# Scaling q by its decay on GpSimd, summing carried and value products in PSUM, and loading expert 0's weights in chunks 1 and 2

### What is the reference?

```python
for t in range(S):
    m_new = np.maximum(f_gate[:, :, t] + m, i_gate[:, :, t])
    f_stab = np.exp(f_gate[:, :, t] + m - m_new)
    i_stab = np.exp(i_gate[:, :, t] - m_new)
    C = f_stab[..., None, None] * C + i_stab[..., None, None] * np.einsum('bhd,bhe->bhde', vt, kt)
    n = f_stab[..., None] * n + i_stab[..., None] * kt
    h_tilde = np.einsum('bhde,bhe->bhd', C, qt)
    denom = np.maximum(np.abs(np.einsum('bhd,bhd->bh', n, qt)[..., None]), 1.0)
    y[:, :, t] = o * h_tilde / denom
...
for e in range(E):                      # expert e of the tokens whose largest logit is e
    h = np.maximum(x[mask] @ w1[e], 0.0)
    out[mask] = gate_w[mask, None] * eom[mask, e, None] * (h @ w2[e])
...
return (sigmoid(x @ w_gate) * (x @ w_val)) @ w_out
```

### What does the change do?

GpSimd multiplies q (`qs`, the copy of q that only `carried` reads) by its decay before the carried product. The decay rows are written once to DRAM (`ecum_d`) and loaded for each unit of chunks 1 to 5 broadcast over the 40 partitions of a head (`load_scale`, three transfers, two buffers). The carried product then opens the accumulation in PSUM that the value products add to, in two banks used in turn; VectorE's `tmp` and `ysum` go, and its later steps read PSUM. Chunk 0 has no carried product any more. The tables hold wlog alone. Expert 0's raw weights are loaded while chunk 1's inputs are, and its high parts in chunk 2.

```diff
+def load_scale(eng, keep, ecum_d, c, b):
+    for j in range(SG):
+        ng = len(range(j, H, SG))
+        row = ecum_d[b:b + 1, j, bass.ds(c, 1), 0:ng * P].rearrange("b c n -> (b c) n")
+        eng.dma_start(keep.wq[b % 2][j * DH:(j + 1) * DH, 0:ng, :].rearrange("d g t -> d (g t)"),
+                      row.to_broadcast([DH, ng * P])).then_inc(keep.wq_in[b % 2], 16)
...
 sync, load_chunk:
                     load_src(sp, keep, c, b)
-                    sp.wait_ge(inter_done, c * B + (b + 1))
                     load_qk(sp, keep, kq_d, c, b)
-                    if raws and b < 3:
-                        load_raw(sp, keep, w1_d, w2_d, 0, 0, keep.raw_first, (b,))
+                    sp.wait_ge(qs_done, c * B + (b + 1 - B))
+                    lone(sp)
+                    load_scale(sp, keep, ecum_d, c, b)
...
 sync, before and in the loads of chunk 1:
+            sp.wait_ge(exp_tab, 2)
+            for b in range(B):
+                for g in range(NG):
+                    h = b * H + g * SG
+                    sp.dma_start(ecum_d[b, 0:HEADS[g], :, g * P:(g + 1) * P], ecum[h:h + HEADS[g], :].rearrange("h (c t) -> h c t", t=P)).then_inc(ecum_out, 16)
...
+                load_scale(sp, keep, ecum_d, 1, b)
+                if b < 3:
+                    load_raw(sp, keep, w1_d, w2_d, 0, 0, keep.raw_first, (b,))
...
 gpsimd, in cleared():
+                for j in range(2):
+                    nc.gpsimd.memset(keep.wq[j][:], 1.0).then_inc(wq_cleared, 1)
...
 gpsimd, in each unit after ks, before old (chunks 1 to 5):
+                        pool.wait_ge(qk_in[b], c * 64 + 64)
+                        lone(pool)
+                        pool.wait_ge(keep.wq_in[b % 2], c * 96 + (b // 2 * 48 - 48))
+                        lone(pool)
+                        nc.gpsimd.tensor_tensor(qs[b], qs[b], keep.wq[b % 2][:], ALU.mult).then_inc(qs_done, 1)
...
-            with pool.Fori(2, NC - 2) as c:
+            chunk(2, highs=True)
+            with pool.Fori(3, NC - 1) as c:
                 chunk(c)
-            chunk(NC - 2, highs=True)
...
 vector, in each unit:
-                nc.vector.tensor_tensor(tmp[:], inter, keep.tab[:, 0, ...], ALU.mult).then_inc(tmp_done, 1)
...
-                nc.vector.tensor_tensor(ysum[:], tmp[:], intra, ALU.add).then_inc(ysum_done, 1)
-                nc.vector.tensor_scalar(den[:], ysum[:, :, DH:V1], -1.0, 1.0, ALU.mult, ALU.max).then_inc(den_done, 1)
-                nc.vector.tensor_tensor(xo[:], ysum[:, :, 0:DH],
+                y = ysum[b % 2]
+                nc.vector.tensor_scalar(den[:], y[:, :, DH:V1], -1.0, 1.0, ALU.mult, ALU.max).then_inc(den_done, 1)
+                nc.vector.tensor_tensor(xo[:], y[:, :, 0:DH],
...
-                nc.vector.tensor_tensor(den[:], den[:], ysum[:, :, DH:V1], ALU.max).then_inc(den_done, 1)
+                nc.vector.tensor_tensor(den[:], den[:], y[:, :, DH:V1], ALU.max).then_inc(y_read, 1)
...
 tensor, carried:
-                pe.wait_ge(tmp_done, U + 1)
+                pe.wait_ge(y_read, U + 1)
+                pe.wait_ge(qs_done, U + (3 - B))
                 for g in range(NG):
                     w = HEADS[g]
-                    last = nc.tensor.matmul(inter[:, g * SG:g * SG + w, :], qs[b][0:w * DH, g, :], cst[b][0:w * DH, g, 0:w, :], start=True, stop=True)
-                last.then_inc(inter_done, 1)
+                    nc.tensor.matmul(ysum[b % 2][:, g * SG:g * SG + w, :], qs[b][0:w * DH, g, :], cst[b][0:w * DH, g, 0:w, :], start=(g == 0), stop=False)
...
 tensor, values:
-                    last = nc.tensor.matmul(intra[:, h, :], prb[j][:, hh, :], v1[b][:, h, :], start=True, stop=True)
+                    last = nc.tensor.matmul(ysum[b % 2][:, h, :], prb[j][:, hh, :], v1[b][:, h, :],
+                                            start=(first_chunk and h == 0), stop=(h == H - 1))
...
 tensor, unit:
-                if not end:
+                if not end and not (first_chunk and b < B - 1):
                     carried(*after(c, b))
```

More of the change, by code:

```diff
@@ L177, in load_cum, with attention @@
                       keep.rows[h0:h0 + H, bass.ds(c * P, P)].bitcast(F32)).then_inc(keep.cum_in[b], 16)
-def attention(nc, keep, ig_d, fg_d, o_d, wr_d, kq_d, kv_d, xs_d, w1_d, w2_d):
+def attention(nc, keep, ig_d, fg_d, o_d, wr_d, kq_d, kv_d, ecum_d, xs_d, w1_d, w2_d):
     with ExitStack() as stack:
@@ L214, in attention @@
         new = m.sb("new", [SR, NG, SG * V1])
-        tmp = m.sb("tmp", [P, H, V1])
-        ysum = m.sb("ysum", [P, H, V1])
         den = m.sb("den", [P, H, 1])
@@ L222, in attention @@
         slot = Slot(nc, keep.wt_at, 0)
-        ig, fg, mx, dec, cum, src, rst, wlog = (slot.sb(n, [BH, S]) for n in ("ig", "fg", "mx", "dec", "cum", "src", "rst", "wlog"))
+        ig, fg, mx, dec, cum, ecum, src, rst, wlog = (slot.sb(n, [BH, S]) for n in ("ig", "fg", "mx", "dec", "cum", "ecum", "src", "rst", "wlog"))
         key_of = slot.sb("key_of", [P, P])
@@ L235, in attention @@
         p_d = [m.ps(f"p_d{g}", [P, SG, P]) for g in range(2)]
-        p_y = m.ps("p_y", [P, 512])
-        p_i = m.ps("p_i", [P, 512])
+        p_y = [m.ps(f"p_y{j}", [P, 512]) for j in range(2)]
         p_u = m.ps("p_u", [P, 512])
         p_t = m.ps("p_t", [P, 512])
-        intra = p_y[:, 0:H * V1].rearrange("p (h v) -> p h v", v=V1)
-        inter = p_i[:, 0:H * V1].rearrange("p (h v) -> p h v", v=V1)
+        ysum = [p_y[j][:, 0:H * V1].rearrange("p (h v) -> p h v", v=V1) for j in range(2)]
         upd = p_u[0:SR, 0:NG * SG * V1].rearrange("p (g n) -> p g n", g=NG)
         p_lg = p_t[:, 400:400 + 2 * E]
-        p_tab0 = p_t[:, 0:2 * BH].rearrange("p (a h) -> p a h", a=2)
-        p_tabs = p_t[:, 0:2 * (NC - 1) * BH].rearrange("p (a c h) -> p a c h", a=2, h=BH)
-        p_dec = p_t[0:SR, 2 * (NC - 1) * BH:2 * (NC - 1) * BH + B * NG * NC].rearrange("p (u c) -> p u c", c=NC)
+        p_tab0 = p_t[:, 0:BH]
+        p_tabs = p_t[:, 0:(NC - 1) * BH].rearrange("p (c h) -> p c h", h=BH)
+        p_dec = p_t[0:SR, (NC - 1) * BH:(NC - 1) * BH + B * NG * NC].rearrange("p (u c) -> p u c", c=NC)
         p_rank = p_u[:, 384:384 + B * E].rearrange("p (b e) -> p b e", e=E)
@@ L258, in attention @@
         intra_done = m.sem("intra_done")
-        inter_done = m.sem("inter_done")
+        qs_done = m.sem("qs_done")
+        wq_cleared = m.sem("wq_cleared")
+        ecum_out = m.sem("ecum_out")
         upd_done = m.sem("upd_done")
-        tmp_done = m.sem("tmp_done")
         old_done = m.sem("old_done")
@@ L264, in attention @@
         state_done = m.sem("state_done")
-        ysum_done = m.sem("ysum_done")
+        y_read = m.sem("y_read")
         den_done = m.sem("den_done")
@@ L330, in _, with load_chunk @@
         def _(sp):
-            def load_chunk(c, raws=False):
+            def load_chunk(c):
                 for b in range(B):
@@ L371, in _ @@
                 load_src(sp, keep, 1, b)
+                if b == 0:
+                    sp.wait_ge(wq_cleared, 2)
+                    sp.wait_ge(ecum_out, 16 * B * NG)
+                sp.wait_ge(qs_done, b + 1)
+                load_scale(sp, keep, ecum_d, 1, b)
+                if b < 3:
+                    load_raw(sp, keep, w1_d, w2_d, 0, 0, keep.raw_first, (b,))
             sp.wait_ge(rows_ready, 6)
@@ L374, in _ @@
                 load_chunk(c)
-            load_chunk(NC - 2, raws=True)
+            load_chunk(NC - 2)
             load_chunk(NC - 1)
@@ L381, in _ @@
         def _(pool):
-            for sem, free in ((v1_done, 4), (ks_done, 4), (old_done, 1), (x_done, 1)):
+            for sem, free in ((v1_done, 4), (ks_done, 4), (qs_done, 2), (old_done, 1), (x_done, 1)):
                 pool.sem_inc(sem, free)
@@ L479, in chunk @@
                     nc.gpsimd.tensor_tensor(ks[b % 2][:, 0:H, :], kv[b][:, 0:H, :],
-                                            keep.tab[:, 1, bass.ds(c, 1), b * H:(b + 1) * H]
+                                            keep.tab[:, bass.ds(c, 1), b * H:(b + 1) * H]
                                             .rearrange("p c h -> p (c h)").rearrange("p (h o) -> p h o", o=1)
@@ L580, in stage_row, with key_exps, carry_exps @@
                 nc.scalar.copy(dst[:, DM:DX], x[:, KF * P:DM]).then_inc(rows_staged, 1)
-            def gate_exps(n, cols):
+            def key_exps(n, cols):
                 act.wait_ge(wlog_ready, 2 * n + 1)
                 nc.scalar.activation(wlog[:, cols], wlog[:, cols], ACT.Exp).then_inc(exp_tab, 1)
-                act.wait_ge(rows_ready, 4 * n + 1)
-                nc.scalar.activation(cum[:, cols], cum[:, cols], ACT.Exp).then_inc(exp_tab, 1)
+            def carry_exps():
+                act.wait_ge(rows_ready, 3)
+                nc.scalar.activation(ecum[:], cum[:], ACT.Exp).then_inc(exp_tab, 1)
             def unit(c, b, par, last=False):
@@ L597, in unit @@
                     keep_transposed(c * B + b)
+                if very_first:
+                    carry_exps()
                 if isinstance(c, int) and c == 0 and b == 2:
```

(54 more changed lines are left out.)

1 line of the change is left out of this document (removed).

### What does the profiler show before the change?

The page is one execution under the profiler, slowest core; times in us unless marked ns, Lnnn a source line. Parts: engine busy times, 40 slices in busy tenths (PEclk is TensorE's granted clock), DMA queues, the critical chain, the costliest instruction groups (busy, mean ns, idle before and its releaser), DMA issues.

```text
span 882.4 us, 16558 instructions
## 1 busy us (share of the span) xinstructions
PE 851.2 (96%) x5033; PEld 758.0 (86%) x5034; DVE 394.1 (45%) x795; ACT 276.4 (31%) x585; POOL 311.6 (35%) x304
## 2 busy tenths in 40 slices
PE   7999999977999999999998999999999999999996
PEld 6888888876899989999997888888888888888885
DVE  8788889877232232322335552232232232232222
ACT  5234444431333233232334342222222222222221
POOL 8425435532889888875011001101101101100101
PEclk9999999979999999999999999999999999999998
DMA  8545588528566666286211010010010010000000
GB/s 290 163 120 160 160 250 249 151 77 254 169 185 195 187 187 187 75 274 123 66 43 54 1 36 1 30 35 1 30 34 2 30 34 3 30 0 0 30 1 30
DMA packets 39167, 87.08 MB, mean 99 GB/s; under 512 B 6504, under 2 KB 24280, under 8 KB 38488
## 3 DMA queue, kind: packets, MB, share of 16 engines
q1 hardware_dynamic: 23816, 38.83, 15.3%
q0 software_dynamic: 11344, 40.30, 15.0%
q10 hardware_dynamic: 3968, 7.47, 2.8%
HBM read 69.84 MB, written 16.34 MB: 98 GB/s over the span
## 4 chain that ended last, share of the span: by engine, by line
PE 74%; DVE 1%; issue 1%; POOL 0%; ACT 0%; DMA 0%; POOLq 0%; SPq 0%; ACTq 0%; DVEq 0%
PE bank L1678 29%; PE bank L1620 11%; PE bank L1694 5%; PE bank L1692 5%; PE bank L1693 5%; PE bank L1637 4%; PE bank L1639 4%; PE bank L1638 4%; PE bank L1629 3%; PE bank L1621 2%; PE bank L1609 1%; PE bank L1665 1%; POOL out L1258 0%; PE bank L1720 0%; DVE wt L146 0%
## 5 line engine op out<-in xcount | busy, mean ns | idle before, releaser
L1678 PE MATMUL bank<-wt 128*128 (+1 forms) x1152 | 274.9, 391 | 1.8 <-DVE eh L1570 1.1
L1678 PEld LDWEIGHTS bank<-wt 128*128 128x128 f32 x1152 | 213.3, 188 | 43.5 <-DVE eh L1570 1.5
L1570 DVE TENSOR_TENSOR eh<-bank,sg 128x512 f32<-128x512 f32 x72 | 49.8, 692 | 214.8 <-PE bank L1678 193.1
L1252 POOL TENSOR_TENSOR yg<-yg,order 128x384 f32<-128x384 f32 x24 | 20.3, 870 | 216.6 <-DMA yg<-ys_sorted 216.5
L1620 PE MATMUL bank<-wt,exh 128*128 (+1 forms) x310 | 93.6, 400 | 1.5 <-DVE exl L1511 1.4
L135 POOL TENSOR_TENSOR wt<-raw,wt 128x2048 f32 (+2 forms) x21 | 89.0, 4239 | 5.0 <-POOL wt L127 3.7
L1692 PE MATMUL bank<-wt,ehh 128*128 128x320 f32 x288 | 90.1, 313 | 0.6 <-DVE ehl L1572 0.6
L1409 ACT CAST ehh<-eh 128x512 fp32r<-128x512 f32 x72 | 44.6, 620 | 142.9 <-DVE eh L1570 142.9
L1694 PE MATMUL bank<-wt,ehl 128*128 128x320 f32 x288 | 89.1, 309 | 0.0
L1693 PE MATMUL bank<-wt,ehh 128*128 128x320 f32 x288 | 88.9, 309 | 0.0
L1527 DVE TENSOR_TENSOR ehl<-bank,ehh 128x512 fp32r<-128x512 f32 x62 | 40.0, 686 | 109.4 <-ACT ehh L1372 105.8
(11 more groups left out here) (260 smaller groups left out, 1418.7 us busy)
## 6 DMA issues: line engine op xcount, KB each, us to landing
raw<-in_w POOLq DMA_DIRECT2D x7, 1280.0 KB, 12.2
kq<-in_kq SPq DMA_DIRECT2D x24, 360.0 KB
raw<-in_w POOLq DMA_DIRECT2D x7, 1024.0 KB, 7.1
kv<-in_kv ACTq DMA_DIRECT2D x20, 320.0 KB, 3.4
yg<-ys_sorted SPq DMA_DIRECT2D x24, 192.0 KB, 2.9
wt<-in_w POOLq DMA_DIRECT2D x16, 256.0 KB, 4.0
xin<-xs_sorted SPq DMA_DIRECT2D x21, 192.0 KB, 3.3
ys_sorted<-ey SPq DMA_DIRECT2D x21, 192.0 KB, 1.9
```

The costliest lines, as they stand in the source:

```text
L1570: nc.vector.tensor_tensor(gt[f % 2], p_v[:], sg[f % 2][:], ALU.mult).then_inc(gt_done, 1)
L1678: last = nc.tensor.matmul(to[:], w, x, start=(i == 0), stop=(i == len(pairs) - 1))
```

### How long did it take before?

| | |
|---|---|
| time, median of 3 runs | 884.66 us (884.63 to 884.75) |
| the profiled execution, its own time and its span | 884.0 us, 882.4 us |
| the attention's units | from about 22 us to 187 us of the span |
| 140 to 160 us: TensorE, VectorE, GpSimd busy, of 20 us | 19.14, 17.52, 8.40 us |
| 40 to 60 us: share of DMA time | 0.43 |
| 140 to 160 us: share of DMA time | 0.95 |
| starts of `carried` (L947), 85.89, 92.42, 99.32, 105.61, 112.60 us | 6.3 to 7.0 us apart |
| `den` (L764), 128x8, of one unit at 93.58 us / at 185.97 us | 0.69 us / 0.17 us |

### What was expected?

TensorE was taken as full in the attention (19.14 of 20 us), VectorE as second limit (17.52). 884.66 - 5 (VectorE's relief) - 3 (chunk 0) + 3.5 (waits) + 0.5 (buffers, transfers) = 880.7 us, range 876.5 to 884.5 us.

### What happened to the run time?

The edit cost 1.2% of the run time.

The changed kernel takes 894.36 us (median of 4 runs, 892.69 to 898.77); the kernel before takes 884.70 us (4 runs, 884.63 to 885.21). The ratio is 1.0115, with an interval of 1.0096 to 1.0133: 9.7 us slower, where 4.0 us faster was forecast. The profiled execution took 892.69 us, its span is 891.1 us.

The account below looks back on a forecast made before the run.

Parts of the forecast that it names:

- carried products and transposes that chunk 0 loses: TensorE in chunk 0: four carried products of six instructions, 0.7 us each, and a few transposes go; 3 us gained.
- VectorE's relief: VectorE in five chunks: tmp and ysum, 0.49 us each per unit, go; about 6 us gained, 5 counted.
- waits for GpSimd's q product after the scatters: TensorE's carried product, behind the scatter of batch 3: 0.9 us of wait, four times, 3.5 us lost.
- the buffers and the new transfers: Clearing two new buffers and the moved and added transfers: perhaps 0.5 us lost.
- moving expert 0's loads gives nothing by itself: Expert 0's loads: no gain from moving them, since no wait for them is seen at a DMA share of 0.95.
- 0.85 us was forecast: GpSimd, each unit: one added multiplication, about 0.85 us by the nearest row.
- the rows named: Profile before, scatter of batch 3: GpSimd's k product ends at 106.3 us, TensorE starts the carried product at 105.6.
- the 1 us by which VectorE's places were to come earlier: At the scatter of batch 3: VectorE's places come about 1 us earlier, leaving 0.9 us of wait expected.
- units of 7.0 us were not units of 6.3 us: A chunk's units lie 6.3 to 7.0 us apart; longer ones coming near 6.3 gain some 1.2 us a chunk.
- The way to the other side: GpSimd paces both scatters, stretches VectorE's state sums, rows late; 2 us wait per chunk, 887 us; slower by over 0.2%: 0.16.

### Why was the prediction wrong?

The prediction was 880.7 us, 4.0 us faster: 3 us from carried products and transposes that chunk 0 loses, 5 us from VectorE's relief, less 3.5 us of waits for GpSimd's q product after the scatters and 0.5 us for the buffers and the new transfers. The kernel took 894.36 us. Below, unit (1,0) is chunk 1, batch 0, and its time is the start of VectorE's sum into the state `cst`.

**The main cause: the input queue.** "Clearing the two new buffers and the moved and added transfers cost perhaps 0.5 us" is the step that failed; the loss that hangs on these transfers is about 10 us. The decay rows are written to DRAM in 12 transfers on SyncE's queue, and issuing them takes 9.14 us just ahead of chunk 1's inputs; chunk 1's first load is issued at 39.27 us and not at 30.00 us, with expert 0's raw weights then between its inputs. TensorE waited 2.3 us for one of them. Its granted clock fell from 1.00 to 0.50 at about 54 us, in that wait, and stayed there until about 71 us, where it finished half as many matmuls. With the rows written in one transfer, and all else as in the change, the kernel took 885.50 us (7.9 us less by the ratios to the kernel before), and that stall was gone. With the q products made ahead of the scatters in both, the kernel with the 12 writes took 892.82 us and the one with a single write 881.10 us (10.5 us by the ratios); in the profiled executions the stretch from unit (1,0) to unit (2,0) takes 37.6 us in the one and 27.8 us in the other.

The stall needs both parts of the change: with the 12 writes in and the weights back in chunk 4 chunk 1 ran undisturbed, and the early loads alone made the kernel before no slower (0.9984, 0.9972 to 0.9997). So "moving expert 0's loads gives nothing by itself" was right, and told nothing of the two together. The Trainium skill (DMA: Bandwidth & Descriptors, Issuing engines are not separate DMA queues) calls the sequencer's time to initiate a transfer usually small beside the transfer itself. The single write agrees, with 0.45 us to issue and 3.0 us until it had landed. What held up chunk 1 was the sum: 12 transfers of 6 or 9 KB took 0.76 us each to issue, one after the other, and the inputs stood behind all of them.

**The second cause: the clock after the forecast wait.** The forecast was that GpSimd's q product would end late behind the scatter and that TensorE would wait for it four times. Both came true: 4.5 us of TensorE's time in four waits (1.68, 0.92, 1.04 and 0.86 us), against 3.5 us forecast, with 1.01 us for one product where 0.85 us was forecast. The nearness of the sum is partly luck: from the rows named, the q product would end 1.5 us after TensorE could start, and less the 1 us by which VectorE's places were to come earlier that is 0.5 us a wait and not 0.9.

What had no place in the forecast is the half clock behind a wait. After 1.7 us of idle time at the start of chunk 2 TensorE ran 88 to 95 us at 0.52 of its clock. From unit (1,3) to unit (2,1) the changed kernel takes 17.7 us, and 14.7 us with the q products made ahead of the scatters. With the rows in one write the clock was at half from 78 to 99 us in the profiled execution. With one write and the q products ahead of both scatters the kernel took 881.10 us (0.9949 of the kernel before, 0.9931 to 0.9967), 4.4 us less than with one write alone by the medians and 6.8 us by the ratios. With matmuls on the identity put into the wait, and GpSimd as late as before, the clock did not fall in the profiled execution. So the idle time is what the fall hangs on, as far as one execution shows it; that kernel took 890.01 us, because the added matmuls outlast the wait and for a further part that is not explained. The Trainium skill (TensorE: Matmul & The Clock Gate, What's actually happening) says that "the default state is throttled, and activity releases the throttle"; the trace agrees in the two levels, 0.50 and 1.00, and in falls that go with idle time.

The other three waits, at the starts of chunks 3 to 5, were followed by no fall, and they cost next to nothing: from unit (2,3) to the last unit the changed kernel takes 79.1 us with these waits in it, and the kernel with the 12 writes and the q products ahead of the scatters takes 78.9 us without them.

**VectorE's relief was mis-sized.** Two of its steps, 0.49 us each, left every unit, and VectorE fell from 17.5 us busy of 20 to about 15.5; the multiplication `xb` gave back 0.38 us of it in each unit, beside GpSimd's k and q products. The forecast put 5 us on the relief. Where no fall of the clock disturbs the comparison, it is little: from unit (1,0) to unit (2,0) the kernel with one write and the q products ahead of both scatters takes 27.80 us and the kernel before 28.01 us, and from (2,0) to the last unit the kernel with the 12 writes and the q products ahead of the scatters takes 99.4 us and the kernel before 100.4 us. That is about 1.2 us over five chunks. TensorE was already busy for 19.1 of 20 us there, and its weight loads' waits for VectorE came to 5.7 us over the whole attention; units of 7.0 us were not units of 6.3 us with waits in them.

**Chunk 0 came out as forecast.** 3 us were forecast for the four carried products and the transposes; the state's sum of unit (1,0) starts 3.3 us earlier in this kernel, and 3.1 to 3.3 us in every variant with the q product on GpSimd. The four products took 0.79 to 0.90 us each in the kernel before. The working had a slip: six times 0.192 us is 1.15 us, and 0.75 us is what the six weight loads took together, since they overlap; the 0.7 us that was used is near the measured one.

**The way to the other side was named, and too cheap.** The prediction's rival had q and decay rows arriving late behind the raw weights, and 887 us. Late inputs did come, but it had no half clock in it and took the queue's order, not its issue time, for the cause; its other part, GpSimd's q product stretching VectorE's state sums, did not come (0.62 us each, as before), and `xb` was stretched in its place. Without either stall the kernel takes about what was forecast, 881.1 us, by chance: the relief counted at 5 us brings 1.2 us, and the waits counted at 3.5 us cost almost nothing where the clock stays.

What stays open: why one wait of about 1 us is followed by half clock and others of the same length are not, and what ends a stretch at half clock, whose length differs from run to run. The run times of all variants with waits lie 6 to 25 us apart, those of the kernel before within 5 us; only one execution of each was profiled. The mean granted clock, which every run has, was 0.975 to 0.979 in the four runs of the changed kernel and 0.988 to 0.995 in those of the kernel before; where the clock fell in the runs that were not profiled is not shown.

### What carries over to other kernels?

- Count the transfers that a change puts on a queue by their issue time, and look up what stands behind them: a dozen small writes held up a chunk's inputs by 9 us, and the loss came with the next large transfer (1,024 KB) in the same queue.
- A wait of TensorE of 1 to 3 us in a stretch where it is otherwise full is not priced by its length: three waits of about 1 us cost next to nothing, one of 1.7 us cost 3 us and one of 2.3 us about 10 us. Read the granted clock of the windows in it and behind it.
- An engine with room on average can still be the last one at one place of the loop; give it the new work where it idles (here ahead of the scatter), not where its queue is late.

### What did the runs show of the hardware?

- TensorE's granted clock fell to half with each of the eight idle gaps of 1.66 us and more that the profiled executions of the changed kernel and its variants have between 50 and 180 us (1.66, 1.66, 1.66, 1.68, 1.99, 2.34, 2.70 and 8.32 us), some in the gap and the others up to 2.1 us after its end. Of seven gaps of 1.04 to 1.25 us only one, of 1.05 us, was followed by a fall; and one fall came 2.1 us after a gap of only 0.60 us (at 184.8 us, in the kernel with the 12 writes and the weights loaded in chunk 4). The length of a single gap below 1.7 us does not tell whether a fall comes.
- The clock then stayed at half for 7 to 21 us, although TensorE was busy all the time once the gap was over.
- VectorE's `xb`, with both operands in SBUF, took 2.08 us in place of 0.49 when GpSimd ran its k and q products back to back: it started at 85.08 us and ended 0.4 us after GpSimd's q product did. The steps that read one operand from PSUM kept their times (0.48 us and 0.15 us) beside GpSimd's work. The Trainium skill (SBUF — State Buffer, Who interferes with whom) says that a VectorE instruction with two SBUF inputs contends with a GpSimd instruction that reads SBUF, and that one with at most one SBUF input, outside the 2-port modes, does not; this trace agrees with both.
- Issuing one small write to DRAM took SyncE 0.76 us (12 in 9.14 us), and the one write of all the rows 0.45 us; most loads of chunk 1 took from 0.4 us (`kq`) to 0.7 us (`lb`) each.
